# Expert stage with 128-token tiles as the stationary operand and an expert's split weights kept on the chip

**Profiler page.** One profiled execution on the slowest core, in us unless ns is written; L12 is line 12 of the kernel. 1 busy time (PEld: TensorE's weight loads), 2 busy tenths in 40 slices (PEclk: granted clock), 3 DMA queues, 4 the chain that ended last, 5 costly groups with the idle time before them and its releaser, 6 DMA issues.

```text
span 1209.0 us, 19272 instructions
## 1 busy us (share of the span) xinstructions
PE 1160.2 (96%) x6358; PEld 1014.6 (84%) x6358; DVE 659.0 (55%) x978; ACT 653.7 (54%) x1047; POOL 525.4 (43%) x382
## 2 busy tenths in 40 slices
PE   4999999999999999999999999994999999999997
PEld 3666666666899999999999999994999999999997
DVE  7888888887455456464655342324344443434443
ACT  5888888887544434443554333332445455444454
POOL 6444555543345334452445222321444454455443
PEclk9999999999999999999999999986999999999999
DMA  2363222224233323342333433333676655666654
GB/s 70 95 194 95 57 57 57 57 57 123 83 105 105 129 81 105 105 132 99 102 104 105 150 101 100 101 111 98 209 236 227 216 174 198 215 228 234 221 197 166
DMA packets 181885, 160.20 MB, mean 133 GB/s; under 512 B 31601, under 2 KB 156017, under 8 KB 181841
## 3 DMA queue, kind: packets, MB, share of 16 engines
q1 hardware_dynamic: 178960, 148.01, 38.4%
q0 software_dynamic: 2880, 11.63, 2.5%
HBM read 141.65 MB, written 19.72 MB: 133 GB/s over the span
## 4 chain that ended last, share of the span: by engine, by line
PE 88%; POOL 4%; issue 2%; DVE 2%; ACT 2%; DMA 1%; SPq 0%; POOLq 0%; ACTq 0%; DVEq 0%
PE banks L1100 12%; PE banks L1137 10%; PE banks L1139 10%; PE banks L1138 10%; PE banks L1196 6%; PE banks L1200 6%; PE banks L1203 6%; PE banks L1269 4%; PE banks L1271 4%; PE banks L1270 4%; PE banks L1062 3%; PE banks L1085 3%; PE banks L1086 3%; PE banks L1050 2%; POOL wout_lo L491 2%
## 5 line engine op out<-in xcount | busy, mean ns | idle before, releaser
L491 POOL TENSOR_TENSOR wout_lo<-w_raw,wout_hi 128x768 fp32r<-128x768 f32 x145 | 268.5, 1856 | 445.7 <-ACT wout_hi L647 442.2
L647 ACT CAST wout_hi<-w_raw 128x768 fp32r<-128x768 f32 x146 | 121.7, 834 | 120.3 <-PE banks L1271 76.9
L1100 PE MATMUL banks<-prob,v_ones 112*128 112x448 f32 x384 | 167.9, 541 | 0.7 <-ACT even_raw L594 0.7
L835 DVE TENSOR_TENSOR win_lo<-w_raw,win_hi 128x768 fp32r<-128x768 f32 x147 | 151.8, 1033 | 28.5 <-ACT win_hi L641 21.5
L842 DVE TENSOR_TENSOR g_raw<-g_raw 128x448 f32<-128x448 f32 x64 | 53.8, 841 | 166.9 <-ACT g_raw L658 166.9
L1196 PE MATMUL banks<-g_hi,wout_lo 128*128 128x448 f32 x384 | 144.1, 375 | 0.2 <-DVE g_lo L844 0.2
L1137 PE MATMUL banks<-xhi,win_lo 128*128 128x448 f32 (+1 forms) x384 | 141.0, 367 | 1.1 <-DVE logits L887 1.1
L1200 PE MATMUL banks<-g_lo,wout_hi 128*128 128x448 f32 x384 | 141.9, 370 | 0.0
L1203 PE MATMUL banks<-g_hi,wout_hi 128*128 128x448 f32 x384 | 141.9, 369 | 0.0
L1138 PE MATMUL banks<-xlo,win_hi 128*128 128x448 f32 (+1 forms) x384 | 140.4, 366 | 0.0
L1139 PE MATMUL banks<-xhi,win_hi 128*128 128x448 f32 (+1 forms) x384 | 140.4, 366 | 0.0
(11 more groups left out here) (148 smaller groups left out, 2344.5 us busy)
## 6 DMA issues: line engine op xcount, KB each, us to landing
w_raw<-in_moe_w_dram SPq DMA_DIRECT2D x168, 384.0 KB, 3.7
w_raw<-in_moe_w_in_dram SPq DMA_DIRECT2D x64, 384.0 KB, 4.0
w_raw<-in_moe_w_out_dram SPq DMA_DIRECT2D x64, 384.0 KB, 4.5
xrow<-sorted_rows SPq DMA_DIRECT2D x11, 772.0 KB, 6.7
sorted_rows<-empty_row SPq DMA_DIRECT2D x8, 772.0 KB, 4.2
qk_raw<-in_q_dram SPq DMA_DIRECT2D x48, 112.0 KB, 2.4
qk_raw<-in_k_dram SPq DMA_DIRECT2D x48, 112.0 KB, 2.3
v_ones<-in_v_dram SPq DMA_DIRECT2D x48, 112.0 KB, 2.5
```

What stands on the lines that cost most here:

```text
L491: pool.tensor_tensor(wout_lo[c % 2][:], w_raw[c % RAW][:, 1], wout_hi[c % 2][:].bitcast(F32), ALU.subtract).then_inc(w_out_low, 1)
L835: dve.tensor_tensor(win_lo[c % 2][:], w_raw[c % RAW][:, 0], win_hi[c % 2][:].bitcast(F32), ALU.subtract).then_inc(w_in_low, 1)
L1100: mm = pe.matmul(weigh, v_ones[r][:, t], prob[m % 3][:, t], start=(t == 0), stop=(t == TB - 1))
```

**Starting point.**

| | before |
|---|---|
| time, median of 3 runs | 1209.83 us (1209.78 to 1210.92) |
| the profiled execution | 1210.9 us, its span 1209.0 us |
| TensorE matmul busy, whole span | 1160.2 us, 96% |
| VectorE, ScalarE, GpSimd busy, whole span | 659.0, 653.7, 525.4 us |
| 845 to 1195 us: TensorE busy, granted clock | 343.71 of 350.00 us, 1.00 |
| 845 to 1195 us: VectorE, ScalarE, GpSimd busy | 144.32, 172.51, 166.32 us |
| 845 to 1195 us: what the DMA engines moved | 214 GB/s at a busy share of 0.64 |
| first matmul of the experts (L1137), last down matmul in the chain (L1271) | at 838.05 us, at 1200.75 us |
| one ScalarE cast of 128x768 (L641), one VectorE subtraction of it (L835), one GpSimd one (L491) | 830, 1033, 1856 ns |
| GpSimd idle for the slots, then storing the sorted rows | 4 stores from 820.54 us, landed 828.57 us; first block landed 832.91 us |

**Task.**

```python
x = attention(q, k, v, g_q, g_k)            # 4 x 12 heads of 448 x 64, fp32; 1792 rows of 768
x = (maximum(x @ w_in, 0) ** 2) @ w_out     # 768 -> 2048 -> 768, the dense stage
logits = x @ w_gate                         # N = 1792 tokens, E = 8 experts
e_idx = argmax(logits, axis=1)              # one expert for each token
gate_w = softmax(logits)[arange(N), e_idx]
eom = sigmoid(x @ w_output_gate)
for e in range(E):
    mask = e_idx == e
    h = maximum(x[mask] @ w1[e], 0)         # 768 -> 1024
    ye = h @ w2[e]                          # 1024 -> 768
    out[mask] = gate_w[mask, None] * eom[mask, e, None] * ye
```

**Change tried.** The expert stage works by experts and, inside an expert, by tiles of 128 rows. An expert's w1 and w2 are loaded and split once, into high and low parts that stay on the chip for all its tiles. The up product has 128 tokens stationary and 512 columns of w1 moving, in two halves of the hidden columns; its result is therefore tokens by hidden columns, and TensorE transposes it (8 transposes of 128x128 in a tile) before the down product, which has the same shape as before. w1 is loaded in rows of 4 KB, where chunks of it came in pieces of 512 bytes. The buffers of the rows and of y are single. ScalarE issues the loads of the rows. The number of tiles of each expert is read from a table. Of the diff, the lines it adds to the expert stage are shown; those it removes stand in the kernel above.

```diff
...
+
+    BT = 128
+    TILES = (N - E) // BT + E
+    TABLE = 24
+    assert TILES + 2 <= TABLE and N <= 16 * BT
...
+            sp.wait_ge(table_set, 4)
+            sp.dma_start(xrow[:], sorted_rows[0:BT]).then_inc(row_loaded, 16)
+            with sp.Fori(0, E - 1) as e:
+                for k in range(KD):
+                    sp.wait_ge(w1_low, 2 * KD * e + KD + k + 1)
+                    load_w1(e + 1, k)
+                for c in range(C2):
+                    sp.wait_ge(w2_low, C2 * e + c + 1)
+                    load_w2(e + 1, c)
+            n = all_tiles(sp)
+            sp.wait_ge(y_stored, 16 * n + 32)
+            sp.wait_ge(row_loaded, 16 * n + 32)
...
+            def store_tile(n):
+
+                pool.wait_ge(y_set_act, n + 1)
+                pool.wait_ge(y_set_dve, n + 1)
+                pool.wait_ge(passed, n + 1)
+                pool.tensor_tensor(turnstile[:], turnstile[:], turnstile[:], ALU.mult).then_inc(passed, 1)
+                pool.indirect_dma_start(out=out, out_offset=bass.IndirectOffsetOnAxis(ap=y_numbers[:].bitcast(U32), axis=0),
+                                        in_=y[:], in_offset=None, bounds_check=last_token, oob_is_err=False).then_inc(y_stored, 16)
+
+            pool.wait_ge(table_set, 4)
+            with pool.Fori(0, E) as e:
+                first, end = tiles_of(pool, e)
+                pool.wait_ge(tile_done, first + 1)
+                for c in range(C2):
+                    if c < HALF_C:
+                        pool.wait_ge(w2_high_act, HALF_C * e + c + 1)
+                    else:
+                        pool.wait_ge(w2_high_dve, HALF_C * e + c - HALF_C + 1)
+                    pool.tensor_tensor(w2_lo[c][:], w2_raw[c][:], w2_hi[c][:].bitcast(F32), ALU.subtract).then_inc(w2_low, 1)
+                with pool.Fori(first, end) as n:
+                    store_tile(n)
+            store_tile(all_tiles(pool))
...
+            def read_turned_rows(n):
+
+                act.wait_ge(xt_turned, n + 1)
+                act.copy(xt_hi[:].rearrange("p (j k) n -> p j (k n)", j=2), banks[:, XT:XT + 2, 0:HALF]).then_inc(xt_high, 1)
+
+            def load_rows(n):
+
+                act.wait_ge(meta_set, 2 * n)
+                row = act.value_load(row_table[0:1, ds(n, 1)], min_val=0, max_val=E * N - BT)
+                act.dma_start(xrow[:], sorted_rows[ds(row, BT)]).then_inc(row_loaded, 16)
+
+            def scale_half(n):
+                act.wait_ge(tile_done, n + 1)
+                act.wait_ge(y_stored, 16 * n + 16)
+                act.activation(y[:, 0:HALF], banks[:, SUM, 0:HALF], ACT.Copy, scale=scales[:, ds(n, 1)]).then_inc(y_set_act, 1)
+
+            act.wait_ge(table_set, 4)
+            read_turned_rows(0)
+            load_rows(1)
+            with act.Fori(0, E) as e:
+                first, end = tiles_of(act, e)
+                for half_done, at in ((up_a_done, 0), (up_b_done, HALF_F)):
+                    act.wait_ge(half_done, first + 1)
+                    for k in range(KD):
+                        act.wait_ge(w1_loaded[k], 16 * e + 16)
+                        act.copy(w1_hi[k][:, at:at + HALF_F], w1_raw[k][:, at:at + HALF_F]).then_inc(w1_high, 1)
+                act.wait_ge(tile_done, first + 1)
+                for c in range(HALF_C):
+                    act.wait_ge(w2_loaded[c], 16 * e + 16)
+                    act.copy(w2_hi[c][:], w2_raw[c][:]).then_inc(w2_high_act, 1)
+                with act.Fori(first, end) as n:
+                    scale_half(n)
+
+                    act.wait_ge(up_a_done, n + 2)
+                    act.activation(h[:, 0:HALF_F], banks[:, UP_A, 0:HALF_F], ACT.Relu).then_inc(h_a_set, 1)
+                    act.wait_ge(h_a_turned, n + 1)
+                    act.copy(h_hi[:, 0:HALF_C].rearrange("p c n -> p (c n)"), banks[:, H_A, 0:HALF_F]).then_inc(h_a_high, 1)
+                    act.wait_ge(up_b_done, n + 2)
+                    act.activation(h[:, HALF_F:F2], banks[:, UP_B, 0:HALF_F], ACT.Relu).then_inc(h_b_set, 1)
+                    read_turned_rows(n + 1)
+                    act.wait_ge(h_b_turned, n + 1)
+                    act.copy(h_hi[:, HALF_C:C2].rearrange("p c n -> p (c n)"), banks[:, H_B, 0:HALF_F]).then_inc(h_b_high, 1)
+                    load_rows(n + 2)
+            scale_half(all_tiles(act))
...
+            dve.tensor_copy(row_table[:], rows_f[:]).then_inc(table_set, 2)
+
+            def low_turned_rows(n):
+                dve.wait_ge(xt_high, n + 1)
+                dve.tensor_tensor(xt_lo[:].rearrange("p (j k) n -> p j (k n)", j=2), banks[:, XT:XT + 2, 0:HALF],
+                                  xt_hi[:].bitcast(F32).rearrange("p (j k) n -> p j (k n)", j=2), ALU.subtract).then_inc(xt_low, 1)
+
+            def keep_meta(n):
+                dve.wait_ge(row_loaded, 16 * n + 16)
+                dve.tensor_copy(scales[:, ds(n + 1, 1)], xrow[:, DM:DM + 1]).then_inc(meta_set, 1)
+                dve.tensor_copy(numbers[:, ds(n + 1, 1)], xrow[:, DM + 1:DM + 2].bitcast(I32)).then_inc(meta_set, 1)
+
+            def scale_half(n):
+                dve.wait_ge(tile_done, n + 1)
+                dve.wait_ge(y_stored, 16 * n + 16)
+                dve.wait_ge(meta_set, 2 * n + 2)
+                dve.tensor_copy(y_numbers[:], numbers[:, ds(n, 1)])
+                dve.tensor_scalar(y[:, HALF:DM], banks[:, SUM + 1, 0:HALF], scales[:, ds(n, 1)], None, ALU.mult).then_inc(y_set_dve, 1)
+
+            keep_meta(0)
+            low_turned_rows(0)
+            with dve.Fori(0, E) as e:
+                first, end = tiles_of(dve, e)
+                for half, at in enumerate((0, HALF_F)):
+                    for k in range(KD):
+                        dve.wait_ge(w1_high, 2 * KD * e + KD * half + k + 1)
+                        dve.tensor_tensor(w1_lo[k][:, at:at + HALF_F], w1_raw[k][:, at:at + HALF_F],
+                                          w1_hi[k][:, at:at + HALF_F].bitcast(F32), ALU.subtract).then_inc(w1_low, 1)
+                dve.wait_ge(tile_done, first + 1)
+                for c in range(HALF_C, C2):
+                    dve.wait_ge(w2_loaded[c], 16 * e + 16)
+                    dve.tensor_copy(w2_hi[c][:], w2_raw[c][:]).then_inc(w2_high_dve, 1)
+                with dve.Fori(first, end) as n:
+                    scale_half(n)
+
+                    dve.wait_ge(h_a_high, n + 1)
+                    dve.tensor_tensor(h_lo[:, 0:HALF_C].rearrange("p c n -> p (c n)"), banks[:, H_A, 0:HALF_F],
+                                      h_hi[:, 0:HALF_C].bitcast(F32).rearrange("p c n -> p (c n)"), ALU.subtract).then_inc(h_a_low, 1)
+                    keep_meta(n + 1)
+                    low_turned_rows(n + 1)
+                    dve.wait_ge(h_b_high, n + 1)
+                    dve.tensor_tensor(h_lo[:, HALF_C:C2].rearrange("p c n -> p (c n)"), banks[:, H_B, 0:HALF_F],
+                                      h_hi[:, HALF_C:C2].bitcast(F32).rearrange("p c n -> p (c n)"), ALU.subtract).then_inc(h_b_low, 1)
+            scale_half(all_tiles(dve))
...
+            def turn_rows(n):
+                pe.wait_ge(row_loaded, 16 * n + 16)
+                if not isinstance(n, int):
+                    pe.wait_ge(xt_low, n)
+                for k in range(KD):
+                    a = k % 3 * P
+                    mm = pe.transpose(banks[:, XT + k // 3, a:a + P], xrow[:, k * P:(k + 1) * P], ident[:])
+
+                    if isinstance(n, int) and k < 3:
+                        mm.then_inc((up_a_done, up_b_done, tile_done)[k], 1)
+                mm.then_inc(xt_turned, 1)
+
+            def up_block(e, k, half):
+                at = half * HALF_F
+                pe.wait_ge(w1_low, 2 * KD * e + KD * half + k + 1)
+                acc, hi, lo = banks[:, UP_A + half, 0:HALF_F], w1_hi[k][:, at:at + HALF_F], w1_lo[k][:, at:at + HALF_F]
+                pe.matmul(acc, xt_lo[:, k], hi, start=(k == 0), stop=False)
+                pe.matmul(acc, xt_hi[:, k], lo, start=False, stop=False)
+                return pe.matmul(acc, xt_hi[:, k], hi, start=False, stop=(k == KD - 1))
+
+            def turn_hidden(bank, c0):
+                for c in range(HALF_C):
+                    mm = pe.transpose(banks[:, bank, c * BT:(c + 1) * BT], h[:, (c0 + c) * P:(c0 + c + 1) * P], ident[:])
+                return mm
+
+            def down_block(e, c):
+                pe.wait_ge(w2_low, C2 * e + c + 1)
+                for lhs, rhs in ((h_lo, w2_hi), (h_hi, w2_lo), (h_hi, w2_hi)):
+                    for j in range(2):
+                        mm = pe.matmul(banks[:, SUM + j, 0:HALF], lhs[:, c], rhs[c][:, j * HALF:(j + 1) * HALF],
+                                       start=(c == 0 and lhs is h_lo), stop=(c == C2 - 1 and lhs is h_hi and rhs is w2_hi))
+                return mm
+
+            turn_rows(0)
+            pe.wait_ge(table_set, 4)
+            with pe.Fori(0, E) as e:
+                first, end = tiles_of(pe, e)
+                with pe.Fori(first, end) as n:
```

(165 more changed lines are left out.)

108 lines of the change are left out of this document (38 added, 70 removed).

**Outcome.** The edit saved 1.2% of the run time.

| | before | after |
|---|---|---|
| time, median | 1210.2 us (4 runs, 1209.78 to 1210.92) | 1196.37 us (4 runs, 1194.48 to 1197.48) |
| profiled execution, its span | 1210.9, 1209.0 us | 1194.48, 1192.8 us |
| expert stage, first up matmul to end of the last down matmul | 838.1 to about 1201 us, 363 us | 835.4 to about 1186 us, 351 us |

The ratio is 0.9884, with a 95% interval of 0.9872 to 0.9896: faster by 13.8 us, where a gain of 29 was forecast. The time lies inside the stated range of 1169 to 1203 us. The profiled execution is the fastest of the four.

A forecast was written before the change was run, and what follows sets the result against it. TensorE was taken to set the end of the expert stage, busy 343.7 of 350 us. First matmul 836.5, 17 tiles 316, waits 18 and tail 8 gave 1179 us, 18 tiles 1197; weighing both, 1181 us, range 1169 to 1203.

The forecast's parts named there:

- The number of tiles, 17 or 18, from the bytes that each block stored: Expert stage: stored bytes divided by 3,072 give real rows; 17 tiles, or 18 if both large experts lie between 385 and 449.
- A tile takes 18.6 us: Expert stage, 128 rows: half a block, 18.0 us, less about 0.4 of waits, plus 0.9 for eight transposes, plus loop overhead.
- New waits of TensorE, 2 us for each of 8 experts and 2 more for the first: 18 us: At each expert's start: ScalarE's twelve w1 and four w2 casts before the first relu, partly under the last down product.
- the waits for its splitting: TensorE's waits for weights split by GpSimd, about 0.4 us for 128 rows, taken to go away.
- Loading should hide, save perhaps behind the two experts with one tile: Expert stage: bulk weight loads were to cost TensorE no time, except possibly behind two one-tile experts; no size given.
- The strongest way to the other side: Expert stage: 18 tiles, with splitting and loading not hiding, 4 us for each expert instead of 2; about 1213 us.
- First matmul at 836.5 us, tail 8 us: Expert stage's start, 838.05 us before, with twice the rows to load and turn first; and 8 us for the tail.
- the sum of the terms: Whole kernel, 17 tiles: first matmul at 836.5, tiles 316, waits 18, tail 8, given as 1179 us; with 18 tiles 1197.

**Why the prediction was wrong.**

The main cause of the measured outcome: the rebuilt stage computes 17 tiles of 128 rows where the stage before computed the worth of 20, which is worth 54 us; splitting each expert's weights in one go at its beginning gives back 41 us, because GpSimd's eight subtractions of 128x768, and the relu of the hidden rows that comes late behind ScalarE's casts, can't hide behind one tile of 18.2 us. The stage before lost only about 3 us, and the new tiles take 3.4 us more, so that some 12.5 us of gain are left in the stage. With the tiles rounded up to 20 the kernel took 1244 us, slower than the 1210 of the kernel before; with the splitting from the second expert on cut to 8 columns it took 1160 us, 36 less than the 1196.4 of the kernel after.

Point by point:

- *The number of tiles, 17 or 18, from the bytes that each block stored.* Right: 17, which was taken as the likelier.
- *A tile takes 18.6 us.* Measured 18.2. The columns that stream are the same, and the added transposes cost 0.09 us each (four in 0.36 us), 0.7 in a tile, rather than 0.11; and a 512-column matmul starts 0.23 us after the one before, a little less than two of 256 columns. 17 tiles took 6.6 us less than forecast.
- *New waits of TensorE, 2 us for each of 8 experts and 2 more for the first: 18 us.* This is the step that failed: measured 41 us. It counted only ScalarE's casts ahead of the relu. That wait was sized about right: with GpSimd's subtractions cut to 8 columns it is what is left, 1.7 us in each of seven experts, 12 us. Left out was GpSimd, and the waits for its splitting were even counted as gone. Its subtraction of 1856 ns stood in the profile before: eight of them make 14.9 us; they wait for ScalarE's first cast of w2, which comes behind twelve casts of w1, so that they begin 4.0 us into the tile; VectorE's casts of w2 lie in between, and the last subtraction ends 20.9 us into a tile of 18.2. It costs 2.2 us in each expert of two tiles or more from the second on; in the first expert it begins 5.8 us into the tile, and 5.7 us are lost in all. With GpSimd's subtractions cut to 8 columns from the second expert on the kernel took 1172.0 us, 24.4 less.
- *Loading should hide, save perhaps behind the two experts with one tile.* Loading hid there as well: with all the splitting cut each of them took 18.2 us. What didn't hide was the splitting: in the two one-tile experts GpSimd was still subtracting for one expert when VectorE had to subtract for the next. VectorE's twelve subtractions took 17.2 us instead of 7.3, and the two experts lost 5.7 and 9.9 us. About 2 of the 9.9 us are the clock: behind a wait of 4.7 us TensorE ran 4.5 us at a granted clock of 0.52, where it was 1.00 in the experts behind it.
- *The strongest way to the other side had 4 us lost for each expert.* That was the true size for the experts of two tiles and more from the second on (3.9 to 4.0 us), priced there as the unlikely case; of the two things named there, splitting and loading that don't hide, it was the splitting.
- *First matmul at 836.5 us, tail 8 us.* Measured 835.4 and 6.8 us. The median of the runs lies another 3.6 us above the span of the profiled execution, 1192.8 us; the sum was made in spans and had left out that a time is 1.6 to 1.9 us longer than its span.

In numbers: the sum of the terms was 1178.5 us; 1178.5 - 1.1 (start) - 6.6 (tiles) + 23 (waits) - 1.2 (tail) = 1192.6 us, against a span of 1192.8. That the time still fell inside the stated range is in part luck: the tiles that were forecast too long hid 6.6 of the 23 us.

That two waits follow each other on TensorE doesn't mean that they add. Moving two of ScalarE's four casts of w2 to VectorE removed the wait for the relu, 1.5 us, and the kernel got slower, 1202.8 us instead of 1196.4: the end of the tile was set by GpSimd's chain, which runs beside both, and VectorE's added casts made that chain longer by 0.9 us. The page "SBUF — State Buffer" of the Trainium skill, section "Who interferes with whom", states that VectorE contends with GpSimd for a shared port pair in its two-port modes, which casts can enter, and that the one that issues first gets the pair for the whole instruction while the other is blocked; it also names VectorE instructions with two SBUF inputs as contending with a GpSimd instruction that reads SBUF. The traces agree: eight subtractions of 1.84 us are 14.7 us, and they took 16.9 us beside four casts of 0.49 us (14.7 + 2.0 = 16.7), and 17.8 beside six (14.7 + 2.9 = 17.6). In which mode the casts ran no trace shows.

What stays open: how much of the 8.2 us that GpSimd cost in the fourth expert, beyond the 2 us of the clock, is its own length and how much the sharing with VectorE; the runs took both away together.

**What to carry to other kernels.**

When work that was spread over a loop is gathered at the start of a long step, list for each engine the whole serial chain of it (when it can begin, how many instructions, what comes after) and compare its end with the length of the step it is to hide behind; here eight subtractions of 1856 ns and a down block of 1.1 us behind them leave 2.2 us of a tile of 18.2 for all that comes ahead of them, and they began at 4.0. The durations stood in the profile before. A smaller tile can win by less padding alone: count the real rows first, and price one tile with its overhead against it. Before an engine is relieved, look whether the wait in view lies on the chain that ends last; the idle time on the engine at the end may only move.

**What the runs showed of the hardware.**

VectorE's and GpSimd's instructions on SBUF operands took much longer beside each other than alone. VectorE's subtraction of 128x512 took 0.68 us alone (median, and the mean of 686 ns with GpSimd's cut) and up to 2.35 us beside GpSimd; GpSimd's of 128x768 took 1.84 us in the median and up to 4.37 us beside VectorE's casts. Even a subtraction of 128x8 on GpSimd took 2.71 us where VectorE's casts ran, against a median of 0.20, in the run with GpSimd's subtractions cut:

```profile
961.22 2.71 POOL L620 TENSOR_TENSOR w_lo<-w_raw,w_hi 128x8 fp32r<-128x8 f32 x1 [14.77 <-ACT w_hi L839]
```

In that run VectorE's four casts ran from 961.91 to 963.87 us, and the subtraction ended at 963.93.

ScalarE stood idle for 2.0 to 2.4 us at the start of each expert with nothing to wait for in the profile ("issue"), where its code reads the two tile numbers of the expert into registers; VectorE's subtractions follow that idle time. It lies on the way to the relu that came late and to GpSimd's first subtraction. That the reading is what takes the time, and what the kernel would gain without it, no run shows.
